# Start order, first group's routing steps and paired copies of the v products in a fused attention and two-stage expert kernel

## What was changed

The change moves work, and takes no part of the computation away. (1) GpSimd's two subtractions of keys go from before its constants to behind the fold of the second pair, and the last four key tiles are transposed and split at steps 4 to 7 (before 2 to 5) and beside pairs 1 and 2 (before 0 and 1). (2) VectorE does the nine small operations on probabilities and biases ahead of the first pair's fold instead of behind it. (3) The second tile's queries are loaded ahead of all values instead of behind them. (4) The first group's third tile is divided at head 26's mask (before 27) and turned at step 34 (before 35), its logits follow in the same step instead of the next, ranks go from step 37 to 36, token sums from 40 to 38, A_START from 42 to 40, and the gather of the first slot goes ahead of GpSimd's two operations on the table. Tile 7 has the new places of its division too. (5) The v products of two heads stand side by side in their PSUM bank and one ScalarE instruction copies both; the waits of TensorE on these copies change with that. TensorE's filler waits for all values to be loaded.

```diff
--- before.py
+++ after.py
@@ -220,7 +220,8 @@
         bank = ctx.enter_context(nc.psum_tensor("bank", [P, 8, 512], F32))
 
         SB, TBK, AVB, MB, TXB = 0, 2, 3, 4, 7
-        SUMS = slice(P, P + W)
+        AVS = 2
+        KEYS_AT = 4
         RING, EXR, FOLDS = 8, 4, 3
         EXP_LAG, SHORT_LAG, TR_LAG, AV_LAG = 5, 6, 8, 9
         PAIRS = HEADS // 2
@@ -228,7 +229,7 @@
         KEY_REST, KEY_FIRST = 2, (0, 1, 3, 4)
         LESS = {3: 0, 4: 1, SPLIT + 3: SPLIT + 1, SPLIT + 4: SPLIT + 2}
         STEPS = HEADS + AV_LAG
-        RANKS_AT, TOKENS_AT, A_START, A_STEP, SPREAD = 37, 40, 42, 7, 5
+        RANKS_AT, TOKENS_AT, A_START, A_STEP, SPREAD = 36, 38, 40, 7, 5
         HB, HTB, YB, XB = 0, 2, 4, 7
 
         def q_at(p):
@@ -238,10 +239,10 @@
 
         def x_at(p):
 
-            return next((t for t in range(T - 1) if p == t * H + (23, 23, 19, 23, 23, 23, 23, 20)[t]), None)
+            return next((t for t in range(T - 1) if p == t * H + (23, 23, 18, 23, 23, 23, 23, 20)[t]), None)
 
         def logits_at(p):
-            return x_at(p - 1)
+            return TB - 1 if x_at(p) == TB - 1 else x_at(p - 1) if x_at(p - 1) != TB - 1 else None
 
         FIRST_AT = HEADS - 16
         EARLY = (62, 63, 65, 66)
@@ -272,6 +273,10 @@
         def head_banks(g):
 
             return (MB, MB + 1) if g == HEADS - 1 else (TBK, AVB)
+
+        def sums_at(g):
+
+            return slice(P + g % AVS * W, P + (g % AVS + 1) * W)
 
         def turned_bank(t):
 
@@ -631,13 +636,13 @@
             sp.dma_start(wg[:, :, :], w_gate.rearrange("(c p) e -> p c e", p=P)).then_inc(small_loaded, 16)
             for t in range(SPLIT + 1, T):
                 load_key(t)
+            sp.wait_ge(turn_made, turn_use["ql", 0])
+            load_q(1)
             for b in range(B):
                 for h in range(H):
                     sp.dma_start(v_one[b][:, h, 0:KC - 1, 0:D], v[b, h, 0:(KC - 1) * P, :].rearrange("(c p) d -> p c d", p=P)).then_inc(v_loaded, 16)
                 sp.wait_ge(v_ones, 3 * b + 3)
                 sp.dma_start(v_one[b][P - KL:P, :, KC - 1, 0:D], v[b, :, (KC - 1) * P:S, :].rearrange("h p d -> p h d")).then_inc(v_loaded, 16)
-            sp.wait_ge(turn_made, turn_use["ql", 0])
-            load_q(1)
             for p in range(STEPS):
                 clock.now = p
                 if x_at(p) is not None:
@@ -688,10 +693,6 @@
                 pool.wait_ge(v_ones, 3 * b + 2)
                 nc.gpsimd.memset(v_one[b][0:P - KL, :, KC - 1, :], 0.0).then_inc(v_ones, 1)
                 pool.wait_ge(v_ones, 3 * b + 3)
-            for t in (SPLIT + 3, SPLIT + 4):
-                pool.wait_ge(k_loaded[t], 16)
-                pool.wait_ge(k_loaded[LESS[t]], 16)
-                nc.gpsimd.tensor_tensor(k_raw[:, t], k_raw[:, t], k_raw[:, LESS[t]], ALU.subtract).then_inc(k_less, 1)
             nc.gpsimd.memset(zero[:, :], 0.0).then_inc(zero_set, 1)
             nc.gpsimd.memset(first_row[:, :], 0.0).then_inc(zero_set, 1)
             pool.wait_ge(zero_set, 2)
@@ -771,14 +772,14 @@
                 nc.gpsimd.indirect_dma_start(xs_raw[:, :], None, x_a, bass.IndirectOffsetOnAxis(ap=GA.tok_i[:, s:s + 1], axis=0)).then_inc(a_xs_loaded, 16)
 
             def beside():
-                yield from clock.until(TOKENS_AT)
-                pool.wait_ge(by_slot_made, 2)
-                nc.gpsimd.tensor_scalar(GA.by_slot_i[:, 0, :], GA.by_slot[:, 0, :], -1.0, None, ALU.add).then_inc(GA.table_made, 1)
-                nc.gpsimd.tensor_copy(GA.by_slot_i[:, 1, :], GA.by_slot[:, 1, :]).then_inc(GA.table_made, 1)
+                yield from clock.until(TOKENS_AT + 1)
                 pool.wait_ge(x_kept, 16 * TB)
                 pool.wait_ge(zero_stored, 64)
                 pool.wait_ge(GA.tokens_made, 2)
                 a_gather(0)
+                pool.wait_ge(by_slot_made, 2)
+                nc.gpsimd.tensor_scalar(GA.by_slot_i[:, 0, :], GA.by_slot[:, 0, :], -1.0, None, ALU.add).then_inc(GA.table_made, 1)
+                nc.gpsimd.tensor_copy(GA.by_slot_i[:, 1, :], GA.by_slot[:, 1, :]).then_inc(GA.table_made, 1)
                 for s in range(1, SPREAD):
                     yield from clock.until(A_START + A_STEP * (s - 1) + 2)
                     a_gather(s)
@@ -792,6 +793,10 @@
             fold_least(1)
             fold_other(1)
             fold_most(1)
+            for t in (SPLIT + 3, SPLIT + 4):
+                pool.wait_ge(k_loaded[t], 16)
+                pool.wait_ge(k_loaded[LESS[t]], 16)
+                nc.gpsimd.tensor_tensor(k_raw[:, t], k_raw[:, t], k_raw[:, LESS[t]], ALU.subtract).then_inc(k_less, 1)
             split_q(1)
             fold_least(2)
             for g in range(ON_DVE):
@@ -802,9 +807,8 @@
                 t = (g - H - 2) // H
                 if g % H == 2 and t >= 0:
                     add_to_sums(t)
-                t = (g - H - 3) // H
-                if t in SOON and g % H == 3:
-                    divided(t)
+                    if t in SOON:
+                        divided(t)
                 t = (g - H - 7) // H
                 if t >= 0 and t not in SOON and g % H == 7:
                     divided(t)
@@ -942,11 +946,18 @@
                 nc.scalar.activation(attT[:, g % 2].rearrange("p c q -> p (c q)"), turned, ACT.Relu).then_inc(attT_copied, 1)
 
             def copy_av(g):
+
                 t, h = g // H, g % H
+                if g < HEADS - 2 and g % 2 == 0:
+                    return
                 act.wait_ge(av_made, g + 1)
-                if h == 0 and t >= 2:
+                if h <= 1 and t >= 2:
                     act.wait_ge(x_ready, t - 1)
-                nc.scalar.activation(av[:, t % 2, h, :], bank[:, head_banks(g)[1], SUMS], ACT.Copy).then_inc(av_copied, 1)
+                if g >= HEADS - 2:
+                    nc.scalar.activation(av[:, t % 2, h, :], bank[:, head_banks(g)[1], sums_at(g)], ACT.Copy).then_inc(av_copied, 1)
+                    return
+                both = bank[:, AVB, sums_at(g - 1).start:sums_at(g).stop]
+                nc.scalar.activation(av[:, t % 2, h - 1:h + 1, :], both.rearrange("p (h w) -> p h w", h=2), ACT.Copy).then_inc(av_copied, 2)
 
             def read_x(t):
                 act.wait_ge(turn_made, turn_use["x", t])
@@ -1074,8 +1085,8 @@
                     read_most_of_x()
                 if 0 <= p - AV_LAG < HEADS:
                     copy_av(p - AV_LAG)
-                if 2 <= p < 2 + T - 1 - SPLIT:
-                    key_high(SPLIT - 1 + p)
+                if KEYS_AT <= p < KEYS_AT + T - 1 - SPLIT:
+                    key_high(SPLIT + 1 + p - KEYS_AT)
                 if logits_at(p) is not None:
                     read_logits(logits_at(p))
                 advance(work_beside)
@@ -1230,7 +1241,6 @@
             subtract_keys(4)
             for t in range(1, SPLIT + 1):
                 key_low(t)
-            fold_first()
             dve.wait_ge(tops_set, 1)
             step = chain(prn_step)
             dve.wait_ge(small_loaded, 64)
@@ -1245,6 +1255,7 @@
             step(nc.vector.tensor_tensor(bias_s[:, :, :], over_e(mod_f[:, 0, :], T), over_t(mbias[:, 0, :], T), ALU.mult))
             step(nc.vector.tensor_tensor(bias_t[:, :, :], over_e(mod_f[:, 1, :], T), over_t(mbias[:, 1, :], T), ALU.mult))
             step(nc.vector.tensor_tensor(bias_t[:, :, :], bias_t[:, :, :], bias_s[:, :, :], ALU.add))
+            fold_first()
 
 
             def find_thresholds(k, before_it, between, work_beside):
@@ -1555,9 +1566,9 @@
                                             f32(high[:, c * n:(c + 1) * n, :]), ALU.subtract).then_inc(done, 1)
 
             def beside():
-                yield from clock.until(RANKS_AT - 2.8)
+                yield from clock.until(RANKS_AT - 3.4)
                 yield from pick(GA, 0, TB, 1)
-                yield from clock.until(RANKS_AT - 1.4)
+                yield from clock.until(RANKS_AT - 1.9)
                 yield from place(GA, 1, clock.until(TOKENS_AT - 1.6))
                 yield from clock.until(FIRST_AT - 5)
                 yield from pick(GB, 0, 1, 1)
@@ -1573,13 +1584,13 @@
                 between = [nothing, nothing, nothing]
                 t = (g0 - H - 4) // H
                 if t in SOON and g0 % H == 4:
-                    between[2] = invert(t)
+                    between[1] = invert(t)
                 t = (g0 - 2 * H) // H
                 if t >= 0 and t not in SOON and g0 % H == 0:
                     between[0] = invert(t)
                 ending = find_thresholds(k, ending, between, work_beside)
-                if g0 < 4:
-                    for t in range(SPLIT + 1 + g0, SPLIT + 3 + g0):
+                if 2 <= g0 < 6:
+                    for t in range(SPLIT - 1 + g0, SPLIT + 1 + g0):
                         key_low(t)
             for run in ending:
                 run()
@@ -1767,7 +1778,6 @@
                     pe.wait_ge(a_hT_copied, 2 * SPREAD)
                 elif g >= 1:
                     pe.wait_ge(attT_copied, g)
```

(11 more changed lines are left out.)

## The program it belongs to

```python
def _attn_ref(q, k, v):                      # q, k, v: (2, 8, 576, 64) float32
   top_k = 32
   scale = 1.0 / np.sqrt(D)
   scores = scale * np.matmul(q, k.transpose(0, 1, 3, 2))
   kth = np.partition(scores, -top_k, axis=-1)[..., -top_k:-top_k + 1]
   mask = scores >= kth
   scores = np.where(mask, scores, -1000000000.0)
   scores = scores - np.max(scores, axis=-1, keepdims=True)
   attn = np.exp(scores)
   attn = attn / (np.sum(attn, axis=-1, keepdims=True) + 1e-09)
   return np.matmul(attn, v).astype(np.float32)

def _moe_ref(x, modality_id, w_gate, modality_bias, w1, w2):   # x: (1152, 512), 8 experts, F = 1024
   logits = x @ w_gate + modality_bias[modality_id]
   e_idx = np.argmax(logits, axis=1)
   logits_s = logits - logits.max(-1, keepdims=True)
   probs = np.exp(logits_s)
   probs /= probs.sum(-1, keepdims=True) + 1e-09
   gate_w = probs[np.arange(N), e_idx]
   out = np.zeros((N, D), dtype=np.float32)
   for e in range(E):
      mask = e_idx == e
      h = np.maximum(x[mask] @ w1[e], 0.0)
      out[mask] = gate_w[mask, None] * (h @ w2[e])
   return out

def _moe2_ref(x, domain_probs, w1, w2):      # 4 dense experts, F = 1024
   p = domain_probs / (domain_probs.sum(-1, keepdims=True) + 1e-09)
   for e in range(E):
      h = np.maximum(x @ w1[e], 0.0)
      out += p[:, e:e + 1] * (h @ w2[e])
   return out

x = attn_out.transpose(0, 2, 1, 3).reshape(B * S, H * D)   # 1152 tokens x 512
return _moe2_ref(_moe_ref(x, ...), ...)
```

## Baseline

| what | value |
|---|---|
| three runs, us | 893.56, 895.61, 901.97 (median 895.61) |
| the profiled execution, its own time and span, us | 892.8 and 890.9 |
| busy over the span | PE 835.3 us (94%), DVE 494.2 (55%), ACT 388.1 (44%), POOL 320.8 (36%) |
| 0 to 20 us | PE 12.92, DVE 8.88, ACT 10.47, POOL 8.24 busy; DMA share 0.94 |
| 20 to 40 us | PE 7.45, DVE 19.69, ACT 9.28, POOL 11.95 busy; granted clock 0.64 |
| 40 to 60 us | PE 18.24, DVE 17.34, ACT 13.16, POOL 19.56 busy; granted clock 0.76 |
| 80 to 100 us | PE 20.00, DVE 20.00, ACT 17.05, POOL 19.48 busy; granted clock 1.00 |
| 160 to 190 us | PE 20.45, DVE 27.36, ACT 16.80, POOL 15.36 busy; granted clock 0.82 |
| 250 to 300 us | PE 49.35, DVE 44.57, ACT 36.16, POOL 38.33 busy; granted clock 1.00 |
| ScalarE's wait for the second tile's queries | 9.48 us, ended at 29.31 |
| TensorE's waits between 158 and 194 us | 1.98 us for a_row_hot, 5.34 us ended at 188.23, 2.07 us for the gathered rows, ended at 192.91 |

### Its profile

How to read it: one execution, slowest core, us unless ns; L and a number is a source line. 1 busy time by engine, 2 the same in 40 slices (tenths; PEclk the granted TensorE clock), 3 DMA queues, 4 the chain that set the end, 5 groups by cost and what they waited for, 6 DMA issues and landing times.

```text
span 890.9 us, 13794 instructions
## 1 busy us (share of the span) xinstructions
PE 835.3 (94%) x4782; PEld 695.8 (78%) x4782; DVE 494.2 (55%) x1439; ACT 388.1 (44%) x724; POOL 320.8 (36%) x284
## 2 busy tenths in 40 slices
PE   5599999859999989989999999999999999999998
PEld 4378878746666656757777999899898999899886
DVE  4999999899897886362752542342131422332111
ACT  4578887648778687332744222122030312122010
POOL 4699998769778689122111300000000000000000
PEclk9689999969999999699999999999999999999999
DMA  9440000054346423147570700211011200000001
GB/s 187 69 153 14 26 14 23 23 193 131 123 147 245 159 100 117 36 137 268 181 268 27 272 1 1 95 54 42 1 55 40 94 0 0 0 0 0 35 24 47
DMA packets 58612, 75.74 MB, mean 85 GB/s; under 512 B 34416, under 2 KB 34416, under 8 KB 58544
## 3 DMA queue, kind: packets, MB, share of 16 engines
q1 hardware_dynamic: 53168, 63.11, 21.8%
q0 software_dynamic: 3296, 11.27, 3.9%
q10 hardware_dynamic: 2080, 0.52, 0.3%
HBM read 63.62 MB, written 11.27 MB: 84 GB/s over the span
## 4 chain that ended last, share of the span: by engine, by line
PE 71%; DVE 11%; ACT 5%; issue 4%; POOL 4%; SPq 3%; DMA 2%; ACTq 0%; DVEq 0%; POOLq 0%
PE bank L1739 17%; PE bank L1741 17%; PE bank L1740 17%; PE bank L1805 5%; DVE tops L1268 5%; PE bank L1904 4%; DVE fold L1272 4%; PE bank L1888 3%; PE bank L1734 2%; PE bank L1775 2%; PE bank L1793 2%; DMA w_raw<-in_moe_w_dram 1%; POOL ex L748 1%; DVE w2l L1554 1%; SPq L636 1%
## 5 line engine op out<-in xcount | busy, mean ns | idle before, releaser
L1268 DVE MAX8 tops<-fold 128x8 f32<-128x288 f32 x432 | 174.3, 447 | 28.4 <-POOL fold L743 28.1
L1151 ACT ACTIVATE hT<-bank 128x384 fp32r<-128x384 f32 x96 | 46.9, 491 | 194.5 <-PE bank L1741 194.5
L1739 PE MATMUL bank<-xT,w1h 128*128 128x384 f32 x384 | 128.8, 336 | 2.4 <-POOL w1l L864 1.8
L1741 PE MATMUL bank<-xT,w1h 128*128 128x384 f32 x384 | 128.4, 334 | 0.0
L1740 PE MATMUL bank<-xT,w1l 128*128 128x384 f32 x384 | 128.3, 334 | 0.0
L1272 DVE MATCH_REPLACE8 fold<-tops,fold 128x288 f32<-128x288 f32 x288 | 125.0, 443 | 0.0
L1676 DVE SCALAR_TENSOR_TENSOR hT<-bank,hT 128x384 fp32r<-128x384 f32 x96 | 52.6, 556 | 126.2 <-ACT hT L1151 125.8
L1741 PE MATMUL bank<-w2l,hT 128*128 128x512 f32 x288 | 112.2, 390 | 0.0
L1740 PE MATMUL bank<-w2h,hT 128*128 128x512 f32 x288 | 112.2, 390 | 0.0
L1739 PE MATMUL bank<-w2h,hT 128*128 128x512 f32 x288 | 112.1, 389 | 0.0
L748 POOL TENSOR_TENSOR ex<-ex,sc 128x576 f32<-128x576 f32 x70 | 98.9, 1414 | 35.5 <-ACT sc L934 35.3
(11 more groups left out here) (287 smaller groups left out, 1455.3 us busy)
## 6 DMA issues: line engine op xcount, KB each, us to landing
w_raw<-in_moe_w_dram SPq DMA_DIRECT2D x92, 512.0 KB, 6.2
q_raw<-in_q_dram SPq DMA_DIRECT2D x18, 128.0 KB, 2.9
v_one<-in_v_dram SPq DMA_DIRECT2D x18, 128.0 KB, 3.7
out_dram<-x_tok SPq DMA_DIRECT2D x9, 256.0 KB, 2.0
y_dram<-zero POOLq DMA_DIRECT2D x2, 1024.0 KB, 6.6
w_early<-in_moe_w_dram SPq DMA_DIRECT2D x4, 512.0 KB, 7.8
y_dram<-b_ys POOLq DMA_DIRECT2D x7, 256.0 KB, 4.2
k_raw<-in_k_dram SPq DMA_DIRECT2D x6, 256.0 KB, 3.8
```

Source lines behind the costliest of these rows:

```text
L1151: nc.scalar.activation(hTh(b)[:, f, :], bank[:, HB + f % 4, 0:BW], ACT.Relu).then_inc(h_high, 1)
L1268: return nc.vector.max(out=found[:, ::-1] if i else found, in_=fold_of(k)[:, j, i, :])
L1739: nc.tensor.matmul(dst, high_lhs, high_rhs, start=start, stop=False)
L1741: return nc.tensor.matmul(dst, high_lhs, low_rhs, start=False, stop=stop)
```

## Expected

VectorE's threshold search was taken to set the pace up to step 42, and TensorE to bound the kernel after A_START. Terms of 4.0 + 4 + 2.8, some 11 us, gave 884.8 us; 885 expected, range 877 to 892.

## On the chip

Slower: a run takes 0.56% more time than it did.

The changed kernel takes 898.14 us (median of nine runs, 897.17 to 902.42) where the kernel before takes 894.69 us (887.92 to 901.97). The ratio is 1.0056, with a 95% interval of 1.003 to 1.0081 (the two medians alone give 1.0039): slower by half a per cent. The profiled execution took 899.53 us, with a span of 897.8 us.

A forecast was written before the change was run, and what follows sets the result against it.

The forecast's parts named there:

- The start: First term, before VectorE's search: fold without GpSimd beside it, small operations ahead; search begins near 18.3, 4.0 us less.
- VectorE's waits: Second term: of VectorE's 6.5 us waiting for GpSimd's folds, 4 us go, as masks' queries come some 10 us sooner.
- The strongest way to the other side: Sooner steps outrun routing, VectorE and TensorE stop 5 us each; filler's wait for values costs first steps 8; 900 us.
- Slots two steps sooner: Third term: TensorE loses two steps' filler, 2.6 us, and a few tenths of idle time; 2.8 in the sum.

## Looking back

### Why the prediction was wrong

The forecast was 885 us, faster by 1.1%, with 877 to 892 as the range. The kernel became slower, ratio 1.0056 (1.003 to 1.0081), 898.14 us.

**Main cause, stated outright.** Two parts of the change cost more than the start gains. First, the later low halves of the last key tiles stop TensorE for 7.79 us at step 8 and starve VectorE for 7.90 us; with TensorE's filler (products whose results nothing reads), whose wait this is, started two steps later, the kernel took 893.03 us, 7.3 us less than the changed one. Second, the earlier routing of the first group and its slots, two steps sooner, delay GpSimd's path at the tail and bring no time back; with these alone at their old steps the kernel took 889.98 us, 10.8 us less. With both edits it took 880.97 us, ratio 0.9858 (0.9816 to 0.99), 17.7 us less than the changed kernel. By the ratios, the rest of the change gains 12.7 us (0.0142 of 895), and these two parts turn that into a loss of 5.0.

**The start: right.** I gave 4.0 us for the fold without GpSimd beside it and for the nine small operations ahead of it; VectorE's search began 3.86 us sooner, at 18.44, and the fold's operations fell from 1.51 and 1.72 us to 0.76. The Trainium skill, page "SBUF — State Buffer", section "Who interferes with whom", says that a VectorE instruction with two SBUF inputs contends with a GpSimd instruction that reads SBUF, and one with at most one does not, outside the modes that use both ports. The trace agrees: the fold (two inputs) was twice as long beside GpSimd's subtraction, and two MAX8 (one input) took 0.81 us both beside GpSimd's fold of the last pair and behind it, with GpSimd idle.

**VectorE's waits: wrong in sign, and too large.** I gave 4 us from the 6.5 us of waits for folds, as the second tile's queries would come some 10 us sooner and GpSimd would have a reserve. The queries did come sooner, with ScalarE's first work on them at 19.63 us instead of 29.31, but the waits grew to 15.2 us. The step that failed is that I read what the later key work does to GpSimd (two subtractions, 3.03 us, done later) and not who waits for its result. In the diff the low halves of tiles 7 and 8 move from beside pair 1 to beside pair 2 of VectorE, and TensorE's filler from step 8 on waits for all of them. In the kernel before this wait ended at 40.48 us, before TensorE came to it; in the changed one VectorE wrote the last two from 44.79 to 46.06 us, and TensorE, ready since about 38.3, stood until 46.12. The strongest way to the other side that I named had a filler that waits 8 us, but for the values of attention; it was the keys. Even without this stop most of the reserve was not there: with the filler two steps later the waits for folds from 20 to 200 us were 6.4 us, and with the earlier routing and slots undone as well 4.9. In that kernel the products of head 7 came 5.5 us sooner than in the kernel before, not 8, so this term gave some 1.6 us beside the start's 3.9. Why no more of it came was not found.

**Slots two steps sooner: wrong, and the larger loss.** I gave 2.8 us for starting the first group's slots at step 40 instead of 42, as two steps less of filler, and took the stretch behind as bound by TensorE up to the end of attention. The step that failed is this bound: with the earlier routing and slots alone undone the kernel was 10.8 us faster, where by my term it would have been 2.8 slower. The comparison from here on is with that kernel. The filler between heads 23 and 65 did shrink, by 2.1 us (8.4 to 6.3), but TensorE's idle time in the same stretch grew by 2.7 (15.4 to 18.1), so that head 65 came at 354.44 against 353.81: nothing gained. The loss is behind it, where TensorE does not bound. GpSimd is almost without a pause from head 62's mask to the fold of the last pair, 27.8 us in the changed kernel and 26.6 with this part undone; its length hardly depends on the slots, but its beginning does. The slots two steps sooner put more of TensorE's work ahead of step 68, and ScalarE's work for that mask stands behind the scores of that step: the v products of step 68 come at 329.90 against 325.23, the mask at 331.47 against 327.95. So the last pair's fold ends 4.72 us later (359.29 against 354.57): 3.52 from the later beginning, 1.20 from tile 7's division, which now stands ahead of that fold. When the fold is there, thresholds, masks and TensorE's last heads follow, and that took 25.35 us (to 384.64) against 19.68 (to 374.25), 5.67 more. The two make 10.39 us, which is the whole difference at the last head. Against the kernel before, the last pair's fold ends 7.36 us later (359.29 against 351.93), and that is most of the 8.69 us by which the last head is late.

**The clock, not in the forecast.** The 5.67 us are longer TensorE instructions. From the products of head 66 to those of the last head the changed kernel has TensorE busy for 20.34 of 21.90 us, and the kernel with the earlier routing and slots undone for 14.66 of 16.23 us, with the same 96 instructions and idle times of 1.56 and 1.57 us. The granted clock in these stretches is 0.63 and 0.89. In the changed kernel TensorE waited 6.42 us for head 66, was busy 1.32 of 5 us from 355 to 360, and the granted clock was 0.50 from 360 to 375 us, its lower level of 1.2 GHz; the ten small products of head 66 took 2.37 us, and ten such products take 1.33 at full clock. With the routing and slots at their old steps slot work still stood beside heads 64 to 66, the wait was 1.89 us and the clock 0.89, 0.77 and 1.00 in the three stretches of 5 us from 355 on. The Trainium skill, page "TensorE: Matmul & The Clock Gate", section "What's actually happening", has these two levels, 1.2 and 2.4 GHz, set by how busy TensorE has recently been; the trace agrees with the levels, as whole stretches show 0.50 and 1.00. The long wait is not the whole reason for the low one: in the kernel before, the wait ahead of head 66 was 1.56 us, and the clock still fell, to 0.66, 0.50 and 0.50 in the three stretches from 355 on. There heads 66 to 71 took 20.61 us at a granted clock of 0.67, only 1.29 us less than in the changed kernel. Why the clock held with this part undone and not in the kernel before stays open.

**Less certain.** GpSimd's four subtractions for the early weights stand in its path; moved behind the last mask, they gave 3.8 us, with an interval (0.999 to 1.0038) that just overlaps the changed kernel's. Tile 7's division put back alone gave 1.1 us, with overlapping intervals (1.0012 to 1.0077). Which piece of the earlier routing (ranks, gather, A_START) weighs most was not separated, as they belong together. With the filler two steps later and the routing and slots undone together, the kernel was 12.7 us faster than the one before, of which 5.6 us are there at head 23, and 4.0 us come between heads 65 and 71. The latter are clock again: from head 66 to 71 TensorE was busy 14.66 us instead of 19.00 for the same 97 instructions, at 0.89 instead of 0.67. The forecast had no such term, so this kernel's 880.97 us does not confirm its sum. The part of the paired copies in it was not isolated.

### What to carry to other kernels

When a diff moves a producer later, list every wait for its semaphore, those of work that only keeps an engine busy too: a filler in an in-order queue stops all that stands behind it. Work taken from beside a late stretch was not free here, though TensorE bounds the average: find which engine is on the path in the last steps, and what its first instruction there waits for. In a program of fixed steps, a table of when each step starts, before and after, shows at once where time is lost and whether it is carried on.

### What the runs showed of the hardware that was not expected

With GpSimd's four subtractions together behind the last mask (362.80 to 373.13 us), VectorE's operations beside them were stretched. GpSimd's and VectorE's timelines in that kernel, then VectorE's in the changed one, where GpSimd is idle from 365.70 us on:

```profile
362.80 10.33 POOL L767 TENSOR_TENSOR w1l<-w_early,w1h 128x1024 fp32r<-128x1024 f32 x4
...
365.95 4.96 DVE L1602 SCALAR_TENSOR_TENSOR ex<-sc,thr,ex 128x576 f32<-128x576 f32 x2
370.84 2.32 DVE L1406 TENSOR_SCALAR turned_less<-ecol,first_less 128x8 f32<-128x8 f32 x1
```

```profile
367.91 1.78 DVE L1602 SCALAR_TENSOR_TENSOR ex<-sc,thr,ex 128x576 f32<-128x576 f32 x2
369.60 0.23 DVE L1406 TENSOR_SCALAR turned_less<-ecol,first_less 128x8 f32<-128x8 f32 x1
```

The two large operations took 4.96 us instead of 1.78. The one on eight columns, whose row names two inputs (ecol and first_less), took 2.32 instead of 0.23 and ended at 373.16, when GpSimd's last subtraction had just ended; a quarter of the 10.33 us is 2.58. A tiny instruction can thus pay for about a whole long one of its neighbour.
